# Gated linear attention with channel mixing: attention weights in two buffers, gate rows in three, exponentials moved ahead of the values

## The edit

`probs` gets a second buffer, chosen by the chunk's parity, and `g_max` a third. In batch 0 the exponentials of chunk c + 1 come, in the list of steps, ahead of the scores of c + 1 and so of the values of c. ScalarE copies the state update out of PSUM at the update step. GpSimd masks the next gate rows ahead of scaling the output gate. The loads of chunk 2 are issued ahead of the output gates and of the gate rows of the later batches.

```diff
--- before.py
+++ after.py
@@ -36,7 +36,8 @@
 GC = GROUP * DV
 NG = -(-H // GROUP)
 HEADS = [min(GROUP, H - GROUP * g) for g in range(NG)]
-GRING = 2
+GRING = 3
+PRING = 2
 RING = 3
 HALF = H // 2
 NBLK = 2
@@ -128,15 +129,11 @@
     for c in range(NC):
         steps.append(("weigh", 0, c, 1))
         if c < NC - 1:
-            steps += [("update", 0, c), ("scores", 0, c + 1)]
+            steps += [("update", 0, c), ("decay", 0, c + 1, 0), ("decay", 0, c + 1, 1), ("scores", 0, c + 1)]
         steps.append(("values", 0, c, 0))
-        if c < NC - 1:
-            steps.append(("decay", 0, c + 1, 0))
         if c > 0:
             steps.append(("finish", 0, c - 1))
         steps.append(("values", 0, c, 1))
-        if c < NC - 1:
-            steps.append(("decay", 0, c + 1, 1))
         if c > 0:
             steps.append(("inter", 0, c))
         if c + 1 < NC:
@@ -246,7 +243,7 @@
 
         g_max = sb("g_max", [P, GRING, H, P])
 
-        probs = sb("probs", [P, H, P])
+        probs = sb("probs", [P, PRING, H, P])
         wv = sb("wv", [P, H, DV])
         state = sb("state", [GR, NG, GC])
         fresh = sb("fresh", [GR, NG, GC])
@@ -465,16 +462,17 @@
             store_g(0)
             load_qk(0, 1)
             sp.wait_ge(rows_out[0], 16)
-            for c in range(GRING):
+            for c in range(2):
                 load_g(0, c)
             sp.dma_start(block[:, :, :], block_in).then_inc(block_arrived, 16)
             load(0, 1)
+            load_g(0, 2)
+            load_qk(0, 2)
+            load(0, 2)
             for c in range(NC):
                 load_o(0, c)
             for b in range(1, B):
                 store_g(b)
-            load_qk(0, 2)
-            load(0, 2)
             for kind, *a in STEPS:
                 if kind == "scores":
                     reload_qk(*a)
@@ -550,13 +548,16 @@
                 pool.wait_ge(w_hi_made, i + 1)
                 pool.tensor_tensor(lo, raw, hi.bitcast(F32), ALU.subtract).then_inc(up_split, 1)
 
-            for c in range(GRING):
+            for c in range(2):
                 g_arrived(0, c)
                 mask(0, c)
             pool.wait_ge(cols_made, 3)
             pool.wait_ge(block_arrived, 16)
+            weigh_v(0, 0)
+            g_arrived(0, 2)
+            mask(0, 2)
             for kind, *a in STEPS:
-                if kind == "scores" and a[1] < NC - 1:
+                if kind == "scores" and 0 < a[0] * NC + a[1] and a[1] < NC - 1:
                     weigh_v(*a)
                 elif kind == "inter" and a[1] < NC - 1:
                     scale_state(*a)
@@ -566,9 +567,8 @@
                     later = at_chunk(a[0], a[1] + GRING)
                     if later:
                         g_arrived(*later)
+                        mask(*later)
                     scale(*a)
-                    if later:
-                        mask(*later)
                 elif kind == "split_w" and a[0] < UP_PIECES:
                     split_w(a[0])
                 elif kind == "mix_parts":
@@ -594,11 +594,11 @@
                 n = 2 * c + h
                 if h == 0:
                     act.wait_ge(g_masked, b * NC + c + 1)
-                if not (first(b) and n < 2):
-
-                    act.wait_ge(valued, b * (2 * NC) + n - 1)
+                if not (first(b) and c < PRING):
+
+                    act.wait_ge(valued, b * (2 * NC) + n + 1 - 2 * PRING)
                 for hd in range(h * HALF, (h + 1) * HALF):
-                    last = act.activation(probs[:, hd], g_max[:, c % GRING, hd], ACT.Exp, scale=-1.0,
+                    last = act.activation(probs[:, c % PRING, hd], g_max[:, c % GRING, hd], ACT.Exp, scale=-1.0,
                                           bias=gate_cols[:, 2 * NC + c, bass.ds(b * H + hd, 1)])
                 last.then_inc(decay_exp, 1)
 
@@ -630,8 +630,8 @@
                 elif kind == "mix_parts":
                     act.wait_ge(mix_in, 32)
                     act.activation(v_hl[:, :], v_raw, ACT.Copy).then_inc(v_hi_made, 1)
-                elif kind == "values" and a[2] == 1 and a[1] < NC - 1:
-                    read_update(*a[0:2])
+                elif kind == "update":
+                    read_update(*a)
                 elif kind == "open":
                     open_gates(*a)
                     if a[1] == 1:
@@ -697,7 +697,7 @@
 
                     pe.wait_ge(y_made, b * NC + c)
                 for hd in range(h * HALF, (h + 1) * HALF):
-                    last = pe.matmul(ps_intra[:, hd * DV:(hd + 1) * DV], probs[:, hd], v_sb[:, c % RING, hd],
+                    last = pe.matmul(ps_intra[:, hd * DV:(hd + 1) * DV], probs[:, c % PRING, hd], v_sb[:, c % RING, hd],
                                      start=True, stop=True)
                 last.then_inc(valued, 1)
 
@@ -893,7 +893,7 @@
                 n = 2 * c + h
                 dve.wait_ge(scored[h], b * NC + c + 1)
                 dve.wait_ge(decay_exp, b * (2 * NC) + n + 1)
-                tile = probs[:, h * HALF:(h + 1) * HALF].rearrange("p a t -> p (a t)")
+                tile = probs[:, c % PRING, h * HALF:(h + 1) * HALF].rearrange("p a t -> p (a t)")
                 dve.tensor_tensor(tile, ps_scores[h][:, :], tile, ALU.mult).then_inc(weighed, 1)
 
             def combine(b, c):
```

## The program it belongs to

```python
for t in range(S):
    m_new = np.maximum(f_gate[:, :, t] + m, i_gate[:, :, t])
    f_stab = np.exp(f_gate[:, :, t] + m - m_new)
    i_stab = np.exp(i_gate[:, :, t] - m_new)
    m = m_new
    C = f_stab * C + i_stab * outer(vt, kt)
    n = f_stab * n + i_stab * kt
    y[:, :, t] = sigmoid(o_gate[:, :, t]) * (C @ qt) / np.maximum(np.abs(n @ qt), 1.0)
...
x = y.transpose(0, 2, 1, 3).reshape(B, S, H * D)
u = x + (x.transpose(0, 2, 1) @ U @ V).transpose(0, 2, 1)
out = u + np.maximum(u @ w_ch1, 0.0) @ w_ch2
```

## Where the time went without the edit

| | |
|---|---|
| median of 3 runs | 422.0 us (421.8 to 423.71) |
| the profiled execution | 424.51 us, span 422.7 us |
| TensorE busy | 376.0 us (89%) |
| VectorE busy | 184.8 us (44%) |
| ScalarE busy | 146.2 us (35%) |
| GpSimd busy | 121.3 us (29%) |
| DMA | 45.78 MB, mean 108 GB/s |

### Profiler output for the unedited kernel

One profiled execution on the slowest core, in us unless ns is written; L12 is line 12 of the kernel. 1 busy time (PEld: TensorE's weight loads), 2 busy tenths in 40 slices (PEclk: granted clock), 3 DMA queues, 4 the chain that ended last, 5 costly groups with the idle time before them and its releaser, 6 DMA issues.

```text
span 422.7 us, 6545 instructions
## 1 busy us (share of the span) xinstructions
PE 376.0 (89%) x2530; PEld 356.7 (84%) x2530; DVE 184.8 (44%) x365; ACT 146.2 (35%) x374; POOL 121.3 (29%) x135
## 2 busy tenths in 40 slices
PE   0598586579998999999989999999999999899997
PEld 0487576468998999998979999989889999899997
DVE  7224645534544454245543453355444532432330
ACT  0464435037434241076341340274442410221210
POOL 0227877201454432004444212014544100000000
PEclk9999999989999999999999999999999999999999
DMA  4999874402455433122354542124430000000001
GB/s 119 280 275 291 293 214 147 122 7 82 147 143 157 136 95 134 64 95 64 122 154 131 162 145 81 38 76 133 136 116 25 2 2 31 17 0 33 16 2 47
DMA packets 25390, 45.78 MB, mean 108 GB/s; under 512 B 3767, under 2 KB 19407, under 8 KB 25359
## 3 DMA queue, kind: packets, MB, share of 16 engines
q1 hardware_dynamic: 25359, 45.36, 34.9%
HBM read 41.32 MB, written 4.03 MB: 107 GB/s over the span
## 4 chain that ended last, share of the span: by engine, by line
PE 77%; DVE 9%; ACT 7%; DMA 3%; issue 2%; POOL 0%; SPq 0%; DVEq 0%; POOLq 0%; ACTq 0%
PE ps_intra L700 10%; PE ps_mlp L797 9%; PE ps_mlp L799 8%; PE ps_mlp L798 8%; PE ps_scores L687 7%; PE ps_mlp L777 7%; PE ps_mlp L778 6%; PE ps_mlp L779 6%; PE ps_mlp L742 4%; PE ps_inter L710 3%; PE ps_mlp L782 3%; PE ps_mlp L781 3%; PE ps_update L721 2%; ACT probs L601 2%; DMA block<-block_in 2%
## 5 line engine op out<-in xcount | busy, mean ns | idle before, releaser
L797 PE MATMUL ps_mlp<-w_down_hi,h_hi 128*128 128x320 f32 x240 | 76.7, 320 | 4.8 <-DVE ut_lo L946 4.8
L951 DVE SCALAR_TENSOR_TENSOR h_lo<-ps_mlp,h_hi 128x384 fp32r<-128x384 f32 x80 | 44.0, 550 | 82.7 <-ACT h_hi L619 82.7
L619 ACT ACTIVATE h_hi<-ps_mlp 128x384 fp32r<-128x384 f32 x80 | 38.8, 488 | 110.1 <-PE ps_mlp L782 110.1
L799 PE MATMUL ps_mlp<-w_down_hi,h_lo 128*128 128x320 f32 x240 | 74.2, 309 | 0.0
L798 PE MATMUL ps_mlp<-w_down_lo,h_hi 128*128 128x320 f32 x240 | 74.2, 309 | 0.0
L601 ACT ACTIVATE probs<-g_max,gate_cols 128x128 f32<-128x128 f32 x192 | 60.4, 390 | 29.3 <-PE ps_intra L700 25.3
L700 PE MATMUL ps_intra<-v_sb,probs 128*128 128x41 f32 x384 | 57.6, 315 | 5.4 <-DVE probs L897 4.1
L700 PEld LDWEIGHTS ps_intra<-v_sb,probs 128*128 128x128 f32 x384 | 55.0, 226 | 7.6 <-DVE probs L897 5.0
L777 PE MATMUL ps_mlp<-ut_hi,w_up_hi 128*128 128x384 f32 x160 | 56.8, 355 | 3.6 <-DVE h_lo L951 2.3
L779 PE MATMUL ps_mlp<-ut_hi,w_up_lo 128*128 128x384 f32 x160 | 54.0, 338 | 0.0
L778 PE MATMUL ps_mlp<-ut_lo,w_up_hi 128*128 128x384 f32 x160 | 54.0, 338 | 0.0
(11 more groups left out here) (79 smaller groups left out, 488.0 us busy)
## 6 DMA issues: line engine op xcount, KB each, us to landing
g_max<-gate_rows SPq DMA_DIRECT2D x24, 512.0 KB, 5.2
qk_sb<-qk_pairs SPq DMA_DIRECT2D x48, 160.0 KB
q_all<-q_heads SPq DMA_DIRECT2D x24, 180.0 KB, 2.7
v_sb<-v_rows SPq DMA_DIRECT2D x24, 164.0 KB, 3.4
k_sb<-k_rows SPq DMA_DIRECT2D x24, 160.0 KB, 2.6
o_sb<-o_rows SPq DMA_DIRECT2D x24, 160.0 KB, 4.0
out<-out_sb SPq DMA_DIRECT2D x24, 160.0 KB, 1.8
scratch<-w_up SPq DMA_DIRECT2D x3, 640.0 KB, 11.2
```

The costliest lines, as they stand in the source:

```text
L619: act.activation(out_ap, in_ap, func).then_inc(mlp_hi, 1)
L797: pe.matmul(o, h_hi[:, m, ts], w_down_hi[:, m], start=(m == 0), stop=False)
L799: last = pe.matmul(o, h_lo[:, m, ts], w_down_hi[:, m], start=False, stop=(m == NM - 1))
L951: dve.scalar_tensor_tensor(out=h_lo[:, m], in0=bank(use, BT), scalar=0.0, in1=h_hi[:, m].bitcast(F32), op0=ALU.max, op1=ALU.subtract).then ...
```

## On the chip

Change in run time: +0.62%.

| | before | after |
|---|---|---|
| median | 423.85 us (421.8 to 425.74, 14 runs) | 426.33 us (423.14 to 432.6, 14 runs) |
| ratio after / before | | 1.0062, 95% interval 1.0038 to 1.0086 |
| the profiled execution | 424.51 us, span 422.7 us | 425.44 us, span 423.7 us |
| TensorE busy | 376.0 us | 374.7 us |

What follows compares the result with a forecast made beforehand. Bound: batch 0's opening attention chunks, where TensorE runs without channel mixing and its next scores wait for VectorE. Sum: 422.0 us, less 0.8 of gains, plus 1.1 for later mixing matrices, gives 422.3 us, range 419.0 to 425.0.

Steps and rivals of the forecast that it cites:

- The exponentials' wait: Batch 0's opening: the first weighting's 1.73 us wait for ScalarE's exponentials is hidden behind TensorE's state term, so removing it gains nothing.
- the opening's period of 9.9 us a chunk: Batch 0's six attention chunks: order on TensorE and VectorE is unchanged, so the period of about 9.9 us stays.
- The strongest way to the other side: Opening: five chunk periods each shrink by the whole 1.7 us wait, about 414 us; chance of over 0.5% faster 0.22.
- The 0.3 us said to be gained in chunk 0: Opening, chunk 0: no state term hides the late weighting, which ran just beyond the values' end; gain 0.3 us.
- The mixing matrices were said to land 1.8 us later: Opening: one more 0.52 MB gate load ahead of them on DMA engines 97% busy delays them about 1.8 us.
- their split to start 1.1 us later: Opening: VectorE's split of the mixing matrices, which held up the next scores, starts about 1.1 us later; cost 1.1 us.
- the prediction's terms for it: End of the opening: 1.1 us lost by the later split, less gains of 0.3 us (chunk 0) and 0.2 us (product).
- The mask's new place: Later batches: GpSimd's mask ahead of scaling may give 0.3 us, as ScalarE keeps its order and TensorE is nearly full.
- nearly full: Later batches: TensorE has almost no idle time, so the change may gain only 0.3 us there.
- VectorE's product that ends the opening: The 1.35 us product at 79.64 us: the mask leaves it but GpSimd's weighting of v runs beside it; gain 0.2 us.

## Looking back

### Why the prediction was wrong

The main cause of the measured loss is one collision. GpSimd's mask, put ahead of its scaling of the output gate, starts when its gate rows land, and in chunk 2 of batches 1 to 3 that is about when VectorE comes to the small denominator operation (L915, eight columns). Where the two met in the trace after, that operation took 0.75 and 0.63 us for 0.17. It stands ahead of the low parts that TensorE waits for at the turning, the point between two halves of the mixing where TensorE transposes the next rows, and the wait there grew from 1.47 to 2.04 and 1.92 us. Behind such a wait the TensorE clock can fall to half for 3.4 us. With the mask ahead in those three chunks alone, and nothing else changed, the kernel before took 427.75 us beside 423.13, ratio 1.0062 (1.0028 to 1.0096), as large as the loss of the full change; with the full change and only those three masks behind the scaling, it took 422.24 us beside 423.13, 0.31% less than before (0.9942 to 0.9996).

The size comes out too, as an estimate. The two longer waits are 1.0 us (0.57 and 0.45). By the mean clocks, 13 runs of the changed kernel had 20 half-speed stretches, 1.5 a run, and 56 runs of the kernel before had 31, 0.55 a run; one more a run, at 1.54 us each, is 1.5 us. Together that is 2.5 us, and 0.62% of the kernel before is 2.6 us. Where in the program the clock fell is seen only in the traces that were kept.

**The forecast.** No change, 422.3 us within 419.0 to 425.0, was said; 426.33 us was measured beside 423.85 for the kernel before, so it was off in its kind and in its range. Of the 4.0 us between forecast and measurement 1.85 us are the base: 3 runs of the kernel before had given 422.0 us, and 14 gave 423.85.

**The exponentials' wait was said to be hidden, and the opening's period of 9.9 us a chunk to stay.** Right. TensorE's idle time ahead of the scores was 1.74 us before and after, and the period 9.9 us (28.43 to 38.32 after, 28.50 to 38.38 before), though ScalarE's wait fell from 29.3 to 5.0 us. With two buffers and early exponentials alone the kernel took 423.7 us against 422.96, ratio 1.0006 (0.9976 to 1.0036). The strongest way to the other side, 1.7 us from each of five periods, did not happen. The 0.3 us said to be gained in chunk 0 were about right: from the start of chunk 1's scores to that of chunk 2's it was 7.83 us before (20.67 to 28.50) and 7.45 us after (20.98 to 28.43).

**The mixing matrices were said to land 1.8 us later, behind one more load of gate rows, and their split to start 1.1 us later.** In the two traces ScalarE had them 1.2 us later (47.33 for 46.15 us) and the split began 0.5 us later (48.20 for 47.70): less than forecast, and that the loads made even this is not shown. The landing scatters from trace to trace: with the full change but GpSimd's old order, and so the new loads, ScalarE had the matrices at 45.11 us, with the old loads between 43.50 and 46.15 us. What the prediction left out is the mask. Ahead of the scaling it runs wholly beside the two splits of the opening, and they took 3.02 to 3.13 and 2.97 to 2.98 us in all four kernels that have it there, 2.76 and 2.62 us in all four others. The opening ended 0.72 us later, and the prediction's terms for it add up to 0.6 us (1.1 less 0.3 and 0.2). That agreement is luck: its 1.1 us came together as 0.5 us of late start and 0.26 and 0.35 us of longer splits.

**The mask's new place "may give 0.3 us" in the later batches.** This is the step that failed, in sign and in size: the new place cost the 0.62% told above, and with the mask put ahead everywhere and nothing else changed the kernel before took 426.71 us beside 422.96, ratio 1.0096 (1.006 to 1.0132). The mask's move did shorten VectorE's product that follows the scaling (mostly 1.35 us before, 1.01 or 0.49 after), but that is off TensorE's path. The prediction called TensorE "nearly full" there and looked no further, though its waits were in the trace of before: three of 1.5 us at the turnings, each behind a chain of VectorE operations. The question that was not asked is what runs on GpSimd beside that chain once the order changes. Before, GpSimd waited 3.7 us for the denominator there, with nothing running on it; its mask now falls into just this time.

That the collision is one for a shared resource shows in the ends. Of the turnings where the two met, take the two in the changed kernel and the first two in the kernel before with those three masks ahead: the mask ended at 126.55, 216.49, 129.74 and 221.56 us, and the small VectorE operation at 126.58, 216.51, 129.76 and 221.59. The VectorE operation just ahead, which reads PSUM and one SBUF tensor, lasted 0.50 us with and without the mask beside it. The Trainium skill, in "GPSIMD Engine Reference", section "Architecture", says that GpSimd's SBUF read and write ports are both shared with VectorE; the traces agree, as the small operation, which reads two SBUF operands, got through only when the mask had ended.

**VectorE's product that ends the opening was to gain 0.2 us, as the mask moves out of it.** Right in its direction: it took 1.01 us for 1.35, and the longer splits outweighed it.

**The clock had no term in the sum.** The granted clock of a stretch was 1.00 nearly everywhere in the trace before, with one stretch at half, behind the opening, and the prediction gave it no price. The traces of the eight kernels (before, changed, and six in between) have three turnings each, 24 in all: of 19 waits of up to 1.70 us none was followed by a fall of the clock, of 5 waits of 1.92 us or more three were (1.92, 2.19 and 2.27 us; not 1.99 and 2.04). Over all runs, 43 of 48 of the kernels with the mask ahead at the turning had a mean clock below 0.999, and 28 of 92 of those without. One fall costs 1.54 us in the trace where it stands alone, against 0.45 us for the longer wait that goes with it. The Trainium skill, in "TensorE: Matmul & The Clock Gate", section "The HAM clock gate", has the array at 1.2 GHz when it has been idle and at 2.4 GHz when busy, with a free-running watch on its activity that does not start with the kernel. By that rule the same wait brings a fall in some runs and none in others; the traces agree, with falls at 1.92 us and none at 2.04 us.

### What to carry to other kernels

Before moving an operation ahead on an engine that is off the critical path, look at what it will now run beside, first of all at the short VectorE operations that TensorE waits behind, and not only at how long its own engine waits. An operation that waits for a DMA, as this mask of 1.1 us, starts whenever that lands; if it must be early, keep it out of the few chunks where a chain of small operations holds TensorE. And count a wait of TensorE that grows from 1.5 to 2 us at more than its 0.5 us (a fall of the clock behind it was 1.54 us more here): read the granted clock of many runs, since one profile may show no fall.

### What the runs showed of the hardware that was not expected

A VectorE operation of 8 columns took up to 0.98 us instead of 0.17 beside a GpSimd mask of 1.09 us: it was not slowed but held until the mask had ended. Longer operations with two SBUF operands did not share either but took turns: in the opening after, the first half of the split of the mixing matrix ended at 49.45 us, the mask, which had started at 48.59, at 50.40 (1.81 us for 1.09), and the second half, started at 49.47, at 51.22, 0.82 us behind the mask. A split of the weights with nothing beside it lasts 0.81 us.

The granted clock is given as 1.00 through the whole opening in both traces, though the products of L742 take 0.87 us there and 0.43 us in later batches: by these lengths TensorE ran at its lower level, and the column did not show it. The twelve products of L742 behind the opening took 6.35 us in the trace before and 5.13 after, so the clock rose at different points, and this is in no mean clock.

The half-speed stretch that follows the opening, where TensorE waits for the first mixing steps, is in the kernel before too: at full clock its runs had a median of 422.5 us, and 18 of 56 runs had one or two stretches, by their mean clocks, and took 424.1 to 426.5 us. With the full change and the three masks of chunk 2 put back it was 1 run of 12, with the early exponentials alone 6 of 12. Whether the 0.31% that this kernel was faster than before comes from fewer such stretches was not separated: at full clock its median was 422.1 us, 0.4 us below that of before.
